# Expert outputs with features on rows, shares multiplied into the hidden tiles, and both first up groups in the attention branches

### What is the reference?

```python
# attention: B, H, S, D = 2, 8, 768, 64; keys kept: the first 8, and the last 96 before each token
x = attn_out.transpose(0, 2, 1, 3).reshape(B * S, H * D)          # 1536 x 512
logits = x @ w_gate                                               # E = 8 experts
P = exp(logits - logits.max())
for _ in range(8):
    P /= P.sum(1, keepdims=True) + 1e-9
    P /= P.sum(0, keepdims=True) + 1e-9
    P *= N / E
for e in range(E):                                                # F = 1024
    out += P[:, e:e + 1] * (np.maximum(x @ w1[e], 0.0) @ w2[e])
h = out @ w_in                                                    # 512 x 2048
y = (h * (1.0 / (1.0 + np.exp(-1.702 * h)))) @ w_out
```

### What was edited?

1. Expert down groups swap operands: `w2` is the stationary side and the hidden tiles move, so that `acc` gets 128 features on rows and 512 tokens on columns (12 tiles: 3 chunks of tokens x 4 blocks of features; the middle chunk holds the last 256 tokens of both batches). The number and the size of the matmuls stay.
2. A share now belongs to a column. The last round writes the shares to a 128x96 table, TensorE turns it once, it goes to DRAM, and each expert's row is broadcast to 128 partitions by DMA (`shares`). VectorE multiplies it into each hidden tile together with relu (`share_product`, in PSUM), ScalarE copies the high part and VectorE subtracts it. The additions to `acc` have no share any more. The first expert's `acc` is scaled by GpSimd, from a table of its own.
3. The 48 transposes at the end of the experts are gone; ScalarE rounds `acc` into `xT_hi`, and GpSimd (4 tiles) and VectorE (8) form `xT_lo`.
4. Both batches' up groups of piece 0 stand in the attention branches, with the mixed tokens of batch 0 begun there; VectorE writes the mixed tokens before piece 1, which becomes a seven-product piece.
5. In piece 32 the mixed tokens follow the gated tiles.

```diff
@@
-        PLAIN = (0, 1, MS, MS + 1)
+        PLAIN = (0, MS, MS + 1)
+        prob_d = nc.dram_tensor("prob_d", (E * TT, P), F32, kind="Internal").ap()
+        X2_POOL = (1, 3, 5, 7)
+        def chunk(x, c):
+            both = x.rearrange("p (b n) -> p b n", b=B)
+            return both[:, :, BANK:S] if c == 1 else both[:, c // 2, 0:BANK]
+        def flat(x, c):
+            return x.rearrange("p (b n) -> p b n", b=B) if c == 1 else x
...
@@ sync
+            sp.wait_ge(s_pcopy, 1)
+            sp.dma_start(prob_d, lmax_diag[0:E * TT, :]).then_inc(s_pd, 16)
+            sp.wait_ge(s_pd, 16)
+            sp.wait_ge(s_tlo, 2)
+            load_shares(1)
+            first_shares(0)
+            first_shares(1)
+            load_weights(1, 1)
+            sp.wait_ge(s_scl, 4)
+            first_shares(2)
...
+            with sp.Fori(2, E) as e:
+                load_weights(e, 0)
+                sp.wait_ge(s_act, e * (8 * PIECES) - 8 * PIECES)
+                load_shares(e)
...
@@ gpsimd
+            split_weights(PIECES, 0)
+            for i in range(TT):
+                c = i // SUB
+                pool.wait_ge(s_pb0[c], 32 if c == 1 else 16)
+                pool.wait_ge(s_yev, (PIECES - 1) * TT + i + 1)
+                pool.tensor_tensor(out=acc[:, i, :], in0=acc[:, i, :], in1=shares0[:, c % 2, :], op=ALU.mult)\
+                    .then_inc(s_scl, 1)
...
+            for n, i in enumerate(X2_POOL):
+                c, k = divmod(i, SUB)
+                pool.wait_ge(s_x2hi, i + 1)
+                pool.tensor_tensor(out=chunk(xT_lo[:, k, :], c), in0=flat(acc[:, i, :], c),
+                                   in1=f32(chunk(xT_hi[:, k, :], c)), op=ALU.subtract).then_inc(s_x2p, 1)
...
@@ scalar
+            def shared(s, j, b):
+                g = s * 2 + b
+                if b == 0:
+                    copy_pair(g, j, b)
+                first_part(s, j, b, 0)
+                copy_sum(g, j, b)
+                first_part(s, j, b, 1)
+                first_part(s, j, b, 2)
+                if b == 0:
+                    copy_pair(g + 1, j, 1)
+                first_part(s, j, b, 3)
...
+            act.wait_ge(s_pturn, 1)
+            nc.scalar.copy(lmax_diag[0:E * TT, :], spot(PIECES - 1, 3)[0:E * TT, 0:P]).then_inc(s_pcopy, 1)
...
+            for i in range(TT):
+                c, k = divmod(i, SUB)
+                act.wait_ge(s_yev, (MS - 1) * TT + i + 1)
+                nc.scalar.copy(chunk(xT_hi[:, k, :], c), flat(acc[:, i, :], c)).then_inc(s_x2hi, 1)
...
@@ vector
+            def to_first_piece():
+                mixes[0] = 0
+                difference(0, B12, B11)
+                less(0, B22, mix_x)
+                copy_logits(1)
+                mix_rest(0, 0, 0)
+                relu_rest(0, 0, 0, 0)
+                copy_logits(2)
+                relu_rest(0, 0, 0, 1)
+                relu_rest(0, 0, 0, 2)
...
+            def share_product(g, j, b, n):
+                tile, at = parts(j, b)[ORDER[n]], b * S + ORDER[n] % 2 * TH
+                dve.wait_ge(s_add, g * 5 + (n + 2))
+                nc.vector.scalar_tensor_tensor(out=tile, in0=tile, scalar=0.0, in1=shares[:, at:at + TH],
+                                               op0=ALU.max, op1=ALU.mult).then_inc(s_act, 1)
...
-                    if e is None:
-                        last = nc.vector.tensor_tensor(out=acc[:, i, :], in0=y, in1=acc[:, i, :], op=ALU.add)
-                    else:
+                    if e is not None:
                         dve.wait_ge(s_scl, i + 1)
-                        share = prob[:, i, e:e + 1] if isinstance(e, int) else prob[:, i, bass.ds(e, 1)]
-                        last = nc.vector.scalar_tensor_tensor(out=acc[:, i, :], in0=y, scalar=share,
-                                                              in1=acc[:, i, :], op0=ALU.mult, op1=ALU.add)
+                    last = nc.vector.tensor_tensor(out=acc[:, i, :], in0=y, in1=acc[:, i, :], op=ALU.add)
                     last.then_inc(s_yev, 1)
...
@@ vector, piece 0
-            relu_rest(0, 0, 0, 2)
+            relu_rest(0, 0, 0, 3)
             difference(0, B22, B12)
-            relu_rest(0, 0, 0, 3)
-            mix_t4(0, 0)
             dve.sem_inc(s_add, 5)
             relu_plain(0, 0, 1)
+            mix_t4(0, 0)
             difference(1, B12, B11)
+            mix_last_rest(0, 0)
+            mix_t2(1, 0)
             dve.wait_ge(s_across, 1)
             link(nc.vector.tensor_reduce(neg_lmax[:, :], spot(0, 3)[:, 0:P], AX.X, ALU.max, negate=True))
-            mix_t2(1, 0)
             difference(1, B22, B12)
...
@@ tensor, down
                     if b == 0 and t >= 4:
-                        pe.wait_ge(s_hlo, g * 4 + (4 + t - 3))
+                        pe.wait_ge(s_hlo, g * 4 + (7 if experts else 4 + t - 3))
...
+                        if experts:
+                            dst = flat(spot(j, DOWN[b][t])[:, :], c)
+                            rows = slice(k * P, (k + 1) * P)
+                            w_hi, w_lo = w2_hi[:, j % 2, f, rows], w2_lo[:, j % 2, f, rows]
+                            x_hi, x_lo = ((x[:, :, f, BANK:S] if c == 1 else x[:, c // 2, f, 0:BANK])
+                                          for x in (hid_hi, hid_lo))
+                            pe.matmul(dst, w_hi, x_hi, start=(f == 0), stop=False)
+                            pe.matmul(dst, w_hi, x_lo, start=False, stop=False)
+                            last = pe.matmul(dst, w_lo, x_hi, start=False, stop=(f == 1))
+                            continue
...
@@ tensor, order
                 logits(0, rows_there)
                 up_plain(0, 0, 0, between=between)
+                up_plain(0, 0, 1, between=lambda n: pe.wait_ge(s_sink, 2) if n == 2 else None)
...
-            pe.wait_ge(s_sink, 2)
-            up_plain(0, 0, 1)
             down(0, 0, 0)
...
-                if s == 1:
-                    up_plain(s, s, 0)
-                else:
-                    up_seven(s, s, 0, mixed=0 if s == 2 else None)
+                up_seven(s, s, 0, mixed=0 if s == 1 else None)
...
-                    for k in range(KT):
-                        last = pe.transpose(x2_bank(t)[:, k * P:(k + 1) * P], acc[:, t, k * P:(k + 1) * P],
-                                            ident[:, :])
-                    last.then_inc(s_x2t, 1)
...
                     if s == MS:
-                        pe.wait_ge(s_x2lo, TB * (b + 1))
-                        up_plain(s, s, b, None if b else lambda n: turn_tokens(((6, 7, 8), (9, 10, 11), (), ())[n]))
+                        pe.wait_ge(s_x2p, len(X2_POOL))
+                        pe.wait_ge(s_x2lo, TT - len(X2_POOL) if b else 2 * SUB - len(X2_POOL))
+                        up_plain(s, s, b)
```

More of the change, by code:

```diff
@@ L107, in attention_moe_ffn @@
         score = sb(band, "score", [P, H, 2, P])
+        inv_row = sb(band, "inv_row", [P, H, D])
+        inv_col = sb(band, "inv_col", [P, HD])
         probT = sb(band, "probT", [P, 2, 2, 2, P])
@@ L218, in attention_moe_ffn @@
         s_scl = sem("s_scl")
-        s_x2t = sem("s_x2t")
+        s_pturn = sem("s_pturn")
+        s_pcopy = sem("s_pcopy")
+        s_pd = sem("s_pd")
+        s_pb = [sem(f"s_pb{b}") for b in range(B)]
+        s_pb0 = [sem(f"s_pb0{c}") for c in range(CH)]
+        s_x2p = sem("s_x2p")
         s_x2hi = sem("s_x2hi")
@@ L642, in weights @@
                 round_down(s, j)
[L644 to L650, removed]
+            round_mix(0, 0, 0)
             act.sem_inc(s_mcp, 3)
             relu_tile(0, 0, 0, 0, plain=True)
-            for n in range(3):
-                relu_tile(0, 0, 0, n + 1, plain=True)
-                round_mix(0, 0, n)
-            relus(0, 0, 1, plain=True)
-            take_outputs(0, 0, 0)
+            round_mix(0, 0, 1)
+            relu_tile(0, 0, 0, 1, plain=True)
+            relu_tile(0, 0, 0, 2, plain=True)
+            relu_tile(0, 0, 0, 3, plain=True)
+            weights(1, 1)
+            relus(0, 0, 1, plain=True)
+            round_mix(0, 0, 2)
+            take_outputs(0, 0, 0, range(4))
+            round_last(0, 0)
+            take_outputs(0, 0, 0, range(4, TB))
+            round_mix(1, 0, 0)
+            take_outputs(0, 0, 1, range(2))
+            round_mix(1, 0, 1)
             act.wait_ge(s_sink, SINK_BASE)
@@ L660, in _ @@
                 .then_inc(s_sexp, 1)
-            round_mix(1, 0, 0)
-            round_mix(1, 0, 1)
-            take_outputs(0, 0, 1, range(3))
+            take_outputs(0, 0, 1, range(2, 4))
             round_mix(1, 0, 2)
[L665 to L670, removed]
+            take_outputs(0, 0, 1, range(4, TB))
+            round_last(1, 0)
+            for s in range(1, PIECES):
                 relus(s, s, 0)
@@ L673, in _, with expert @@
                 weights(s + 1, s + 1)
-            act.wait_ge(s_sink, SINK_BASE + 8 * SINK_ROUNDS)
-            scale_first(range(TB))
-            def expert(e, first=False, last=False):
+            act.wait_ge(s_pturn, 1)
```

(56 more changed lines are left out.)

276 lines of the change are left out of this document (132 added, 144 removed).

### What did one profiled run look like?

How to read it: one execution, slowest core, us unless ns; L and a number is a source line. 1 busy time by engine, 2 the same in 40 slices (tenths; PEclk the granted TensorE clock), 3 DMA queues, 4 the chain that set the end, 5 groups by cost and what they waited for, 6 DMA issues and landing times.

```text
span 1366.1 us, 21107 instructions
## 1 busy us (share of the span) xinstructions
PE 1353.2 (99%) x7190; PEld 1207.8 (88%) x7190; DVE 863.9 (63%) x1625; ACT 494.4 (36%) x1015; POOL 394.7 (29%) x297
## 2 busy tenths in 40 slices
PE   8999999999999999999999999999999999999999
PEld 6778999999999999999999999999999998888888
DVE  6768676656655555565655555565565578666666
ACT  6863224333322222333332222333333245443332
POOL 2340322222333322222233332222223210233320
PEclk9999999999999999999999999999999999999999
DMA  7501000101011110000001110000000110011102
GB/s 257 207 32 32 32 31 32 32 31 32 32 35 43 46 31 31 31 31 31 31 31 45 38 41 31 31 31 31 32 32 31 48 46 1 31 32 46 36 13 93
DMA packets 19090, 60.73 MB, mean 44 GB/s; under 512 B 2624, under 2 KB 3648, under 8 KB 18496
## 3 DMA queue, kind: packets, MB, share of 16 engines
q1 hardware_dynamic: 19008, 59.80, 12.9%
HBM read 56.64 MB, written 3.15 MB: 44 GB/s over the span
## 4 chain that ended last, share of the span: by engine, by line
PE 96%; DVE 2%; ACT 1%; POOL 0%; issue 0%; DMA 0%; POOLq 0%; ACTq 0%; DVEq 0%
PE bank L1385 16%; PE bank L1386 16%; PE bank L1387 16%; PE bank L1326 14%; PE bank L1329 14%; PE bank L1328 14%; PE bank L1470 2%; PE bank L1455 2%; PE bank L1435 2%; PE bank L1479 0%; PE bank L1588 0%; POOL bias L360 0%; PE bank L1289 0%; DVE bank L1030 0%; DMA cnt_i<-counts 0%
## 5 line engine op out<-in xcount | busy, mean ns | idle before, releaser
L1385 PE MATMUL bank<-w_hi,hid_hi 128*128 128x512 f32 x960 | 374.5, 390 | 1.3 <-DVE hid_lo L1035 1.3
L1386 PE MATMUL bank<-w_lo,hid_hi 128*128 128x512 f32 x960 | 373.8, 389 | 0.0
L1387 PE MATMUL bank<-w_hi,hid_lo 128*128 128x512 f32 x960 | 373.7, 389 | 0.0
L1113 DVE SCALAR_TENSOR_TENSOR acc<-bank,prob,acc 128x512 f32<-128x512 f32 x336 | 252.0, 750 | 178.1 <-PE bank L1387 176.3
L416 POOL TENSOR_TENSOR w_lo<-raw_up,w_hi 128x1024 fp32r<-128x1024 f32 x40 | 97.2, 2430 | 787.0 <-ACT w_hi L446 787.0
L1326 PE MATMUL bank<-xT_hi,w_hi 128*128 128x384 f32 x704 | 237.8, 338 | 4.4 <-issue 2.3
L1329 PE MATMUL bank<-xT_hi,w_lo 128*128 128x384 f32 x704 | 237.2, 337 | 0.0
L1328 PE MATMUL bank<-xT_lo,w_hi 128*128 128x384 f32 x704 | 236.7, 336 | 0.0
L554 ACT COPY spare<-bank 128x384 f32<-128x384 f32 x72 | 34.5, 479 | 527.1 <-PE bank L1329 527.1
L1385 PEld LDWEIGHTS bank<-w_hi,hid_hi 128*128 128x128 f32 x960 | 180.2, 188 | 37.9 <-issue 2.0
L1387 PEld LDWEIGHTS bank<-w_hi,hid_lo 128*128 128x128 f32 x960 | 180.2, 188 | 37.6
(11 more groups left out here) (123 smaller groups left out, 1513.3 us busy)
## 6 DMA issues: line engine op xcount, KB each, us to landing
raw_up<-w_up SPq DMA_DIRECT2D x40, 512.0 KB, 3.2
raw_dn<-w_down SPq DMA_DIRECT2D x40, 512.0 KB, 3.3
k_sb<-k_band SPq DMA_DIRECT2D x6, 512.0 KB, 6.9
v_sb<-v_band SPq DMA_DIRECT2D x6, 512.0 KB, 7.7
y<-acc SPq DMA_DIRECT2D x12, 256.0 KB, 2.1
q_sb<-qT SPq DMA_DIRECT2D x8, 256.0 KB, 4.6
k_sb<-k_band SPq DMA_DIRECT2D x2, 1024.0 KB, 10.9
v_sb<-v_band SPq DMA_DIRECT2D x2, 1024.0 KB, 13.0
```

The lines of the kernel that those rows point to most:

```text
L1113: last = nc.vector.scalar_tensor_tensor(out=acc[:, i, :], in0=y, scalar=share, in1=acc[:, i, :], op0=ALU.mult, op1=ALU.add)
L1385: pe.matmul(dst, hi, w2_hi[:, j % 2, f, :], start=(f == 0), stop=False)
L1386: pe.matmul(dst, hi, w2_lo[:, j % 2, f, :], start=False, stop=False)
L1387: last = pe.matmul(dst, lo, w2_hi[:, j % 2, f, :], start=False, stop=(f == 1))
```

### What were the times without the change?

| what | value |
|---|---|
| median of 3 runs | 1367.52 us (1367.42 to 1369.19) |
| the profiled execution | 1367.98 us, span 1366.1 us |
| granted TensorE clock, mean of the span | 0.999 of full speed |
| chain that ended last | PE 96%, DVE 2%, ACT 1% |
| busy share | PE 99%, DVE 63%, ACT 36%, POOL 29% |
| a steady expert piece on TensorE | 28.9 us |
| one VectorE pass over 128x768 (mixed tokens) | 0.96 us |
| one GpSimd pass over 128x1024 (w_lo, L416) | 2.43 us |

### What did the forecast say?

The prediction took TensorE, 96% of the chain, to bound the kernel throughout. Its terms, -5.2 - 2.0 - 1.8 - 0.4 + 0.6 = -8.8 us, gave 1358.7 us, range 1354 to 1365 us.

### What happened to the run time?

New time over old: 1.0021, so close to no change.

The changed kernel takes 1370.33 us (median of 15 runs, 1370.27 to 1371.16), the kernel before 1367.42 us, again over 15 runs; the ratio is 1.0021 with a 95% interval of 1.0014 to 1.0028. It is slower, and outside the forecast range of 1354 to 1365 us. Its profiled execution has a span of 1368.6 us, 2.5 us over that of before.

The account below looks back on a forecast made before the run.

Parts of the forecast that it names:

- eight share products: In each expert piece: near 0.56 us each, less 12 x 0.06 us in additions; about 3.7 us more VectorE work, off the path.
- 1.3 and 1.2 us waits: Piece 32: TensorE's waits for hid_lo and acc go for the most part, with mixed tokens behind gated tiles; 1.8 us less.
- 12 matmuls fewer: Piece 1: 42 instead of 48 matmuls in each batch, at 0.17 us each; 2.0 us less.
- VectorE's lateness for the first pair sum: Piece 1: VectorE, with mixed tokens, column sums and hidden tiles to do first, is about 0.6 us late; 0.6 us more.
- the gap of 2.3 us: Ahead of the first piece's second up group: mainly branch exit, moves behind that group and stays; 0.4 us less credited.
- the 48 transposes: End of the experts: removing them takes 5.2 us off TensorE, as eight add 0.87 us to the chain.
- The swapped down groups: Expert down groups: as many matmuls of the same size, so no change in time.
- The shares' way through DRAM: With GpSimd's 12 scalings (some 15 us), it was to fit into piece 4.
- The prediction's own way to a slower kernel: Middle chunk of down groups finds VectorE 0.6 us late in 28 expert pieces: +16.8 us, 1375.5 us; chance of slower 0.07.

### Why was the prediction wrong?

The forecast was 1358.7 us, 8.8 us under the kernel before; measured were 1370.33 us. The work that it took off TensorE did come off. What it took for granted, that VectorE would keep up with the new order, did not hold in three places, and they cost more than was saved.

1. **The main cause: 0.18 us in each of 28 expert pieces, 5.1 us.** The prediction said that eight share products (about 0.56 us each) make VectorE's load some 23 of 28.9 us in a piece and so stay off the path. The size was right (558 ns each; a piece's VectorE operations last 22.8 us in sum, in a piece that is in fact 31 us long). The step from the load of a piece to "off the path" was not. In the seven-product scheme TensorE's second up group waits, after its fifth product, for a pair sum by VectorE. That sum stands behind batch 0's last low part, which waits for a ScalarE copy. With the share products, and with ScalarE's copies of two tiles of batch 1 now ahead of its copy for that low part, this low part ended 12.1 us into the piece instead of 9.2, and the pair sum ended at 619.1 us where it was needed a few hundredths of a us earlier, so the two up groups took 14.81 us instead of 14.63. With the pair sum moved ahead of that low part, and every operation kept, they took 14.63 us and the kernel 1365.13 us, 5.2 us less than the changed kernel. Another repair, ScalarE's copy for the low part made earlier, failed: it delayed a copy that TensorE needs still sooner, and the kernel took 1371.34 us.

2. **Pieces 32 and 33: 3.2 us lost where 1.8 were to be won.** The prediction took the 1.3 and 1.2 us waits of before to go when the mixed tokens are put behind the gated tiles. The one of 1.2 us went; waits for hidden tiles came to 4.9 us in four places, instead of 1.3 us in one. Part of it is contention. The kernel before rounded piece 33's weights on ScalarE ahead of piece 32's gated tiles, so that GpSimd's passes over them (1103.9 to 1108.7 us) were over before VectorE formed mixed tokens (from 1117.5 us on). The changed kernel rounds them between the two batches' gated tiles, and GpSimd works from 1118.7 us on, at the same time as VectorE. ScalarE's order was read in the two traces and not changed by itself in a run. VectorE passes with both inputs in SBUF then took 3.07 us instead of 0.96. This agrees with the rule of the Trainium skill, page "SBUF — State Buffer", section "Who interferes with whom", by which such passes contend with a GpSimd instruction that reads SBUF. With one wait added, so that GpSimd starts behind the first difference of mixed tokens, the passes took 0.96 us and the kernel 1367.75 us, 2.6 us less. Waits of 2.6 us together for the hidden tiles of piece 33 stayed. With GpSimd held back for piece 34 too, and VectorE's old order of piece 33 restored, one wait of 2.7 us stayed; in that run three passes right ahead of the late tiles still took 1.39 us, 1.3 us too much together. (The change also gives the mixed tokens a buffer of their own and so drops a wait of GpSimd, but that wait only held the mixed weights of piece 34, from 1148.3 us on before and from 1124.7 us on now.) How much of what stays is contention, and how much the new order of piece 32, was not separated.

3. **Piece 1: 2.0 us of matmuls saved, nothing gained.** Its 12 matmuls fewer were counted at 2.0 us and VectorE's lateness for the first pair sum at 0.6 us. That lateness is the mis-sized term: TensorE waited 2.0 us for the column sums and then lost some 1.7 us to the pair sum. In the changed kernel's profile the second loss looks like a slow clock (0.66 over 136 to 140 us, ten matmuls 0.32 us apart instead of 0.17) and a wait of 0.3 us. But in two runs with the same work there (one with GpSimd held back in piece 32, one with the pair sum first in the expert pieces) the clock stayed at 1.00, the wait was 1.7 us, and the stretch as long (16.83 us against 16.85). VectorE has 22.6 us of passes between batch 1's hidden tiles and that pair sum (120.1 to 142.8 us), and it began them late, behind passes that GpSimd had stretched. Which of the two matters more stays open: with GpSimd held back at this place the contention only moved to later passes, the pair sum still started at 142.85 us (142.76), and the kernel took 1370.55 us. With piece 1 at eight products again, and the column sums ahead of the last difference, the kernel took 1368.08 us, 2.25 us less than with the saving.

4. **The branch exit: better than said.** The prediction let the gap of 2.3 us between the first piece's two up groups stay, behind the moved group, and credited 0.4 us. Behind two up groups the gap was 0.5 us, and no slow matmuls followed; before, the first of that group stood 0.32 us apart and more for some 3 us. Piece 0's up stretch fell by 3.2 us. Why the gap shrank was not tested. It need not all have been exit from the branch: before, the second up group also waited for a step of VectorE that ended 0.6 us into the gap, and this wait now stands inside the group. Of the 3.2 us, 2.3 went again in the down stretch, to the late column sums of point 3.

5. **Right:** the 48 transposes came off. The stretch that held them fell by 4.9 us (5.2 forecast): without them and without any wait it would be some 33.0 us (16.33 and 16.7 us for such groups) instead of 38.64, but it is 33.78 us, as TensorE waits 0.56 us for GpSimd's low parts of piece 32's weights, which now stand behind GpSimd's share of the new tokens. The swapped down groups cost nothing (16.33 us in both). The shares' way through DRAM, and the scalings on GpSimd, left the first expert piece at the length of the others (14.81 and 16.33 us). The prediction's own way to a slower kernel, a down group that waits for three hidden tiles of batch 1, does not show: the down stretch is 16.33 us in every steady expert piece. The kernel was slower by another wait of the same kind, in the up group instead of the down group.

The three repairs together (pair sum first, GpSimd and VectorE reordered in pieces 32 to 34, piece 1 at eight products) took 1360.89 us, 9.4 of the 11.6 us between forecast and time. Of the rest, 1.4 us is a slow clock behind a wait of 2.7 us that stayed in piece 33: its down stretch took 17.84 us, against 16.42 us in a profile where the clock did not fall.

### What carries over to other kernels?

When an engine that is 99% busy waits for one that is 69% busy, the load of the second says nothing; find in the trace how long before its use each result is ready, above all one that is needed in the middle of a group, and check what stands in front of it in program order, and how much later that ends with the change. A delay of 0.18 us is too short for the list of waits and shows only when the same stretch is measured in both traces, and in a loop it may be the largest item. A slow clock is not always a loss: where the next result is late anyway, TensorE would have waited for it at full speed. And two engines may keep out of each other's way only by the order of a third: before a change moves work, see in the trace what ran beside it and what will.

### What did the runs show of the hardware?

- A VectorE pass over 128x768 with both inputs in SBUF takes 0.96 us alone, 3.07 us beside GpSimd passes over 128x1024, and 1.38 us beside those over 128x256. GpSimd's passes grow as well, from 2.43 to 3.15 us and from 0.75 to 1.34 us. VectorE passes that read one input from PSUM and one from SBUF keep their 0.56 us, and GpSimd its 2.43 us.
- The times fit turns rather than sharing: GpSimd's first pass of piece 32 ended at 1121.34 us (1118.68 + 2.66), and the VectorE pass begun at 1119.08 us ended 0.8 us later, at 1122.15 us, about its own length; GpSimd's next then ended 2.3 us after that. The Trainium skill, page "SBUF — State Buffer", section "Terms", says that VectorE and GpSimd share a pair of ports that one of them holds for its whole instruction, while the other is blocked fully; the trace agrees with it.
- A VectorE operation with one SBUF input can be hit too: a product of a 128x128 tile with a value per row took 0.29 us without GpSimd and 2.27 us beside it. The Trainium skill, page "SBUF — State Buffer", section "Who interferes with whom", lists tensor_scalar among the operations that can enter a mode with two ports and can then contend with GpSimd; this row agrees with it.

```profile
108.79 2.27 DVE L1123 TENSOR_SCALAR lmax_diag<-ident,lmax_part 128x128 f32<-128x128 f32 x1
```

- After a wait of some 2 us TensorE's clock fell in some profiles and not in others. Over 384 columns its matmuls stood 0.32 us apart instead of 0.17 for a while after 2.3 us of idle time in the kernel before (granted clock 0.58 over 110 to 114 us), and, from 1.5 us after the wait on, after 2.0 us in the changed kernel (0.66). With the same work before them they kept their 0.17 us after 1.9 and 2.2 us in two other profiles (1.00). After 2.7 us those over 512 columns stood 0.42 us apart in one profile (0.72) and 0.23 us in another of almost the same kernel (1.00). The slow rows are TensorE's lower level, 1.2 instead of 2.4 GHz. In the 512-column case this made the stretch 1.4 us longer; in the changed kernel's piece 1 it cost nothing, as the next wait was shorter by as much.
